# The order of one DMA queue in an attention and MLP kernel: head 0 of the second pair is assembled ahead of four loads

### What is the reference?

```python
q_bits = (np.einsum('bhsd,dk->bhsk', q, proj) > 0)          # 6 bits a token; k_bits likewise
mask = q_bucket[:, :, :, None] == k_bucket[:, :, None, :]
scores = np.where(mask, scale * q @ k.T, -1e9)
attn_out = softmax(scores) @ v                              # (2, 8, 768, 64)
x = attn_out.transpose(0, 2, 1, 3).reshape(1536, 512)
x = ((x @ w1) * (x @ w2)) @ w3 @ w_out                      # d_ff 1024
out = (sigmoid(x @ w_gate) * (x @ w_val)) @ w_out2          # d_ff 1536
```

### What was edited?

In the first call of `pair` of the queue's program (p = 0), the assembly of head 0 of pair 1 is issued first, ahead of the loads of w3 and v for pair 1 and of q and k for pair 2. Its own waits (the q and k parts, the scaled codes, the six scored tiles of head 0 of pair 0) are as before. All other pairs keep their order, and no transfer is added or taken away.

```diff
             def pair(p, first=False, last=False):
 
+                if first:
+                    assemble(0, p + 2, STEPS * p + QT)
                 load_w3(p + 1, 0, p + 1)
                 load_v(p + 1, 0, p + 1)
                 if not first:
                     write_rows(p)
                     spread_rows(p)
                 if not last:
                     load_qk(p + 2, 4 * p + 5, p + 2)
-                assemble(0, p + 2, STEPS * p + QT)
+                if not first:
+                    assemble(0, p + 2, STEPS * p + QT)
                 load_w3(p + 1, 1, p + 1)
                 load_v(p + 1, 1, p + 1)
                 assemble(1, p + 2, STEPS * p + STEPS)
```

### What does the profiler show before the change?

One profiled execution on the slowest core, in us unless ns is written; L12 is line 12 of the kernel. 1 busy time (PEld: TensorE's weight loads), 2 busy tenths in 40 slices (PEclk: granted clock), 3 DMA queues, 4 the chain that ended last, 5 costly groups with the idle time before them and its releaser, 6 DMA issues.

```text
span 753.5 us, 12557 instructions
## 1 busy us (share of the span) xinstructions
PE 726.4 (96%) x4136; PEld 675.4 (90%) x4136; DVE 435.0 (58%) x834; ACT 431.0 (57%) x815; POOL 364.1 (48%) x306
## 2 busy tenths in 40 slices
PE   6779999999999898999999999999999999999998
PEld 4668898989889787999999999999999999988886
DVE  5758898898988998434245435541442435865100
ACT  5758888888888887544546334635345355805100
POOL 3868476583759796556448300246436534330000
PEclk9999999999999999999999999999999999999999
DMA  5694554655654311100100000001100110501001
GB/s 138 229 195 122 128 154 112 164 155 128 168 126 120 80 30 28 30 28 29 56 28 28 1 1 1 28 29 29 57 28 28 50 34 0 167 1 70 29 29 42
DMA packets 28403, 54.61 MB, mean 72 GB/s; under 512 B 5056, under 2 KB 13584, under 8 KB 28368
## 3 DMA queue, kind: packets, MB, share of 16 engines
q1 hardware_dynamic: 28064, 54.12, 26.7%
q10 hardware_dynamic: 304, 0.07, 0.0%
HBM read 32.18 MB, written 3.19 MB: 47 GB/s over the span
## 4 chain that ended last, share of the span: by engine, by line
PE 81%; DVE 7%; ACT 3%; issue 2%; SPq 2%; DMA 2%; POOL 1%; DVEq 0%; ACTq 0%; POOLq 0%
PE pair_bank L1400 14%; PE pair_bank L1401 14%; PE pair_bank L1402 14%; PE bank L1313 6%; PE pair_bank L1298 6%; PE bank L1400 6%; PE bank L1401 6%; PE bank L1402 6%; PE bank L1328 6%; DVE pt_lo L1034 2%; PE bank L1362 2%; DVE rowmax L986 2%; PE bank L1363 2%; PE bank L1361 2%; DMA sq<-q_codes 1%
## 5 line engine op out<-in xcount | busy, mean ns | idle before, releaser
L1163 DVE TENSOR_TENSOR u<-bank,u 128x384 f32<-128x384 f32 x80 | 44.4, 556 | 136.5 <-ACT u L674 126.9
L674 ACT ACTIVATE u<-pair_bank 128x384 f32<-128x384 f32 x120 | 58.6, 491 | 106.8 <-PE pair_bank L1402 106.8
L1034 DVE TENSOR_TENSOR pt_lo<-bank,pt_hi 128x384 fp32r<-128x384 f32 x192 | 97.7, 550 | 24.7 <-ACT pt_hi L674 24.0
L674 ACT ACTIVATE pt_hi<-bank 128x384 fp32r<-128x384 f32 x192 | 83.7, 488 | 36.8 <-PE bank L1313 36.2
L714 ACT ACTIVATE prob<-pair_bank,ebias,escale 128x768 f32<-128x768 f32 x96 | 95.7, 997 | 10.7 <-DVE ebias L997 10.7
L1298 PE MATMUL pair_bank<-mk,sq 128*128 128x384 f32 x384 | 91.0, 359 | 7.0 <-DMA sq<-q_codes 4.0
L986 DVE TENSOR_REDUCE rowmax<-pair_bank 128x1 f32<-128x768 f32 x96 | 90.8, 946 | 8.5 <-PE pair_bank L1298 8.5
L1313 PE MATMUL bank<-ident,prob 128*128 128x128 f32 x576 | 82.5, 278 | 8.1 <-DVE pt_lo L1034 6.9
L1313 PEld LDWEIGHTS bank<-ident,prob 128*128 128x128 f32 x576 | 66.6, 141 | 24.8 <-issue 6.8
L1400 PE MATMUL pair_bank<-y_hi,g_hi 128*128 128x384 f32 x240 | 80.2, 334 | 0.0
L1298 PEld LDWEIGHTS pair_bank<-mk,sq 128*128 128x128 f32 x384 | 62.1, 189 | 12.6 <-issue 9.7
(11 more groups left out here) (170 smaller groups left out, 1891.3 us busy)
## 6 DMA issues: line engine op xcount, KB each, us to landing
sq<-hl SPq DMA_DIRECT2D x45, 192.0 KB
mk<-hl SPq DMA_DIRECT2D x15, 384.0 KB
qk_raw<-in_qk SPq DMA_DIRECT2D x7, 768.0 KB, 5.6
w_raw<-in_w SPq DMA_DIRECT2D x16, 256.0 KB, 2.8
v_raw<-in_v SPq DMA_DIRECT2D x16, 192.0 KB, 2.7
wo_raw<-in_wo SPq DMA_DIRECT2D x12, 256.0 KB, 3.5
out<-out_sb SPq DMA_DIRECT2D x12, 256.0 KB, 2.0
mk<-hl SPq DMA_DIRECT2D x15, 192.0 KB
```

What stands on the lines that cost most here:

```text
L674: return act.activation(dst, src, ACT.Copy)
L1034: dve.tensor_tensor(pt_lo[(k // UQ) % 2][cut], t_bank[j][:, 0:384].rearrange("p (t n) -> p t n", t=3), pt_hi[(k // UQ) % 2][cut].bitcast(F ...
L1163: dve.tensor_tensor(acc, src, acc, ALU.add).then_inc(done, 1)
```

### What were the times without the change?

| | |
|---|---|
| time, median of 3 | 753.37 us (752.71 to 755.84) |
| profiled execution | 755.34 us, span 753.5 us |
| granted TensorE clock, mean | 0.998 |
| TensorE busy (PE) | 726.4 us, 96% |
| VectorE (DVE), ScalarE (ACT), GpSimd (POOL) busy | 435.0, 431.0, 364.1 us |
| share of TensorE in the chain that ended last | 81% |
| DMA | 54.61 MB, 28403 packets |

### Did it help?

The edit hardly moved the run time (-0.43%).

The changed kernel took 749.78 us (median of 10 executions, 748.43 to 750.35) against 752.62 us of the kernel before (median of 10, 750.39 to 755.84): ratio 0.9957, 95% interval 0.9941 to 0.9974, that is 0.43% faster. (The ratios in this text are estimated from all executions of both kernels; they are not the quotients of the medians, which here is 0.9962.) The profiled execution was the fastest of the ten, 748.43 us, span 746.6 us; the profile of before, of 755.34 us, was near the slow end of its kernel.

What follows compares the result with a forecast made beforehand. The queue was taken to bound the kernel at the first pair's end: 3.95 us of wait plus 1.7 of clock, 5.6 at best, about 5 after some given back, 753.4 to 748.4 us, range 746.8 to 751.8.

Steps and rivals of the forecast that it cites:

- The whole wait of 3.95 us should go: First scores of the second pair: head 0's last piece lands at 42 to 45 us, before TensorE wants it at 45.54.
- Both the earlier start and the bytes ahead: Assembly of head 0 of pair 1: can begin 3.8 us earlier and no longer queues behind 1.2 MB of loads.
- The wait also cost clock, 1.7 us at most: TensorE behind the wait: granted clock was 0.85 over 11.5 us; most of the 1.7 us was expected back.
- 3.95 + 1.7 = 5.6 us: TensorE's wait plus the clock lost behind it: the gain at best, expected to reach the kernel's end.
- Some of it I give back: Later loads, head 1's assembly and GpSimd's next split cut the gain from 5.6 to about 5 us.
- the other side: Displaced q and k load and head 1's copies land late, TensorE waits 4 us or more, about 754; slower had 0.06.

### Why was the prediction right, and where it was off?

The forecast was 748.4 us, 746.8 to 751.8, with 0.68 for a gain of over 0.5%. The kernel took 749.78 us against 752.62, ratio 0.9957: faster and inside the range, but within 0.5%, the case that had 0.26. The cause was right; the gain in the median was 2.8 us where 5 were forecast, and the width of the range covers that.

**The main cause** is a wait of TensorE, of 0 to some 4 us from execution to execution, that the change takes away. The first scores of the second pair need head 0's nine copies. In the kernel before those began about 11.8 us ahead of their use, behind 1216 KB of loads, and took 10.9 us in one profile and 15.5 and 15.9 in two others: TensorE waited 0, 3.95 and 4.14 us. In the changed kernel they begin 15.1 us ahead with nothing in front and take 9.3 us, so there are 5.8 us to spare, and the median fell from 752.62 to 749.78 us. With 1536 KB of extra copies ahead of them in the changed kernel they landed 5.6 us later, and it still took 750.01 us; with 768 KB more in the kernel before, TensorE waited 5.6 us and it took 756.86 us, against 754.39 beside it.

**"The whole wait of 3.95 us should go": right.** The assembly was forecast to land at 42 to 45 us and landed at 38.34, in a trace where TensorE came to it at 44.14. So the step was right and the earliest landing forecast still 3.7 us too late: the assembly began at 29.02 us and not at 30.09, as that whole execution ran about 1 us ahead, its issue took 8.0 us instead of the 9.1 of before, and the tail behind it 1.3 instead of 6.4.

**"Both the earlier start and the bytes ahead": right, and neither was needed in full.** With only the q and k load moved behind the assembly, which then began no earlier, the kernel took 750.33 us, with only the w3 load and its wait moved 749.94, with the changed order held until the condition on which the kernel before starts, the low part of w3, 749.16; the kernel before beside these had 753.60. An earlier start with all 1216 KB still ahead was not run.

**"The wait also cost clock, 1.7 us at most": right.** Behind waits of 3.95, 4.14 and 5.60 us the granted clock averaged 0.85, 0.86 and 0.82 over 49.5 to 61 us, a mix of the two levels of 2.4 and 1.2 GHz, and the next two steps took 1.45 to 1.6 us longer than the 6.88 us of the profiles without. In the execution of 748.43 us, without the wait, the clock stayed at 1.00 and the same two steps took 6.88 us. The length of one wait doesn't settle it: behind one of 2.78 us the clock stayed at 1.00, and in a kernel with the q and k load of pair 1 moved ahead of head 1 it fell for 3.4 us after each of two waits of 2.1 and 2.0 us. A run with 32 transposes in the idle time, at 1.00 and 2.4 us faster, can't decide it, as its copies also landed 2.4 us earlier in the profile. The Trainium skill, "TensorE: Matmul & The Clock Gate", section "Loop structure matters more than you think", shows, as a bad loop, a TensorE that idles for a transfer ahead of every tile and drops to the lower clock; for single waits, the three profiles with the longer ones agree (0.82 to 0.86), and the one of 2.78 us does not.

**The term that was mis-sized: 3.95 + 1.7 = 5.6 us, taken for every execution.** The price was read from one profile, of an execution of 755.34 us where the median given was 753.37, and that difference was not used. Of 107 executions of the kernel before 37 took under 751.5 us (the one profiled without the wait took 750.43), and 46 took 753.5 or more. The change removes some 5.5 us where the wait is 4 us long, less where it is shorter, and nothing where there is none; the mean fell from 752.8 to 749.7 us, 3.1 us, over the ten executions each of the result. So the gain depends on how often the wait comes up, and that itself changed: between 4 of 27 and 19 of 35 executions were under 751.5 us in different sets. Beside another set of executions, in which the kernel before had a median of 750.84 us, the changed kernel with 1536 KB more was only 0.27% faster. What the change takes away is a spread: 748.43 to 750.35 us instead of 750.39 to 755.84.

**"Some of it I give back": not seen.** The displaced loads had slack: they were not waited for in the changed kernel's profile; q and k of pair 2 had landed at 44.62 us and were used at 53.3. The reason given for the other side was real in kind: with that load issued 12.5 us later still, the kernel took 751.36 us.

**What stays open** is why the copies take 9 to 11 us in one execution and 14 to 16 in another of the same program. It isn't only the transfers queued behind: with the queue held until head 0 had landed, one profile still had 14.3 us. The delay is there before anything follows: at the end of the last issue 93 to 111 of 132 semaphore records were outstanding in three late profiles, that one among them, and 56 in the early one. In the last 2 us of the held one the 16 DMA engines were busy to 0.08 in the mean while 36 records came in, so bytes alone don't explain its tail. What slows them, no run here shows.

### What carries over to other kernels?

A wait read from one profile is a price only for executions like that one: set the profiled execution's own time beside the median and the range of ten or more executions first, and where it lies off by a good part of the wait (here 755.34 against a median of 753.37 us, for a wait of 3.95), profile another execution. Three executions hid it: none was under 752.7 us. For a transfer that feeds a busy engine, work out lead less duration; near zero it is a matter of chance, and reordering the queue so that the transfer with the earliest use goes first removes the spread even where the median hardly moves. A margin won for one consumer may not be spent on a chain that has others: follow every user first.

### What did the runs show of the hardware?

The duration of nine identical copies on the queue went from 10.9 to 15.9 us between executions of one program, and nearly all of that is behind the last issue: 1.8 us in one profile, 6.4 and 7.0 in the others. Semaphore records can come in after the packets: in one profile the last packet ended at 47.17 us and the landing was at 48.12, with 19 of 132 records in that last microsecond. An idle stretch of 2.78 us left TensorE's clock at 1.00, and stretches of 3.95, 4.14 and 5.60 us went with a mean of 0.82 to 0.86 from 49.5 to 61 us; but in another kernel two stretches of 2.1 and 2.0 us were each followed by 3.4 us at the lower level (1.2 GHz). The time at which TensorE came to the second pair varied by up to 2.2 us (44.14 to 46.35) between profiles whose order up to that place was the same but for the queue's loads, which is as much as some of the effects studied here; the mean granted clock over 13 to 30 us, 1.00 in the first and 0.90 in the last, accounts for a part of it at most.
